# Softmax turns ahead of two score tiles in a row, zero products on all 128 rows, and other load and wait orders, in a fused attention, gating and Fourier-mixing kernel

## The diff under test

The turns of pair `i // 2` stand ahead of both S tiles of the two steps on TensorE, in place of between them. On VectorE both low parts of a pair stand in the even step, ahead of the maximum of that step. The hash of heads 2 and 3 is one step later. The loads of heads 2 and 3 are issued earlier and their rounding is done by VectorE in place of ScalarE. The last head's scaling on GpSimd waits for the gated low parts. In the mixing, the zero product takes all 128 rows in place of 64, the first two channel tiles of the second batch are made in halves that alternate, with finer waits and an earlier turn, and one `add_mixed` stands ahead of `fold_zero`.

```diff
-HASH_1 = 3
+HASH_1 = 4
@@ sync: loads
             stack(1)
+            load_qk(2)
+            load_qk(3)
             load_v(0)
             stack_bits(1)
-            load_qk(2)
-            load_qk(3)
             load_v(1)
@@ gpsimd: scale_x
+                if n == NH - 1:
+                    pool.wait_ge(g_lo_ready, 2 * CT)
                 pool.wait_ge(rec_loaded[par], 16 * (slot + 1))
@@ scalar: loop
-                if i % (2 * T) == 8 and 1 < pair + 2 < NPAIR or i == 0:
-                    hi_qk(2 if i == 0 else 2 * (pair + 2))
-                if i % (2 * T) == 10 and 1 < pair + 2 < NPAIR or i == 1:
-                    hi_qk(3 if i == 1 else 2 * (pair + 2) + 1)
+                if i % (2 * T) == 8 and 1 < pair + 2 < NPAIR:
+                    hi_qk(2 * (pair + 2))
+                if i % (2 * T) == 10 and 1 < pair + 2 < NPAIR:
+                    hi_qk(2 * (pair + 2) + 1)
@@ vector
+            def hi_qk(n):
+
+                dve.wait_ge(qk_scaled, n - 1)
+                dve.wait_ge(hashed, n // 2)
+                dve.wait_ge(first_rows, 2)
+                dve.wait_ge(set_loaded[n - 2], set_count(n - 2))
+                dve.tensor_copy(qk_hi[n % 2][:, :], qk_raw[n][:, :]).then_inc(qk_hi_ready, 1)
@@ vector: loop
                     take_sums((i - 4) // 2)
-                if 0 <= i + S_LEAD < UNITS:
-                    maximum(i + S_LEAD)
+                if i == 0:
+                    maximum(S_LEAD)
                 if i % 2 == 0 and 0 <= i < UNITS:
                     turned_lo(i // 2, 0)
-                if i % 2 == 1 and 0 <= i < UNITS:
                     turned_lo(i // 2, 1)
+                if i != 0 and 0 <= i + S_LEAD < UNITS:
+                    maximum(i + S_LEAD)
+                if i in (1, 2):
+                    hi_qk(i + 1)
@@ vector: mixing
             fold_tile(1, 5)
+            add_mixed(0, 2)
             fold_zero(1)
-            for t in range(2, T):
+            for t in range(3, T):
                 add_mixed(0, t)
@@ tensor: loop
             for i in range(FIRST, UNITS):
+                if i % 2 == 0 and 0 < i:
+                    turn_probs(i // 2)
                 if 0 <= i + S_LEAD < UNITS:
                     scores(i + S_LEAD)
-                if i % 2 == 0 and 0 <= i:
-                    turn_probs(i // 2)
+                if i == 0:
+                    turn_probs(0)
@@ tensor: along_channels
-            def along_channels(b, t):
+            def along_channels(b, t, parts=range(CM)):
...
-                for m in range(CM):
+                for m in parts:
                     if t == 0:
-                        pe.wait_ge(seq_lo_ready, 2 * (len(SEQ) * b + 3 + m))
+                        pe.wait_ge(seq_lo_ready, 2 * (len(SEQ) * b + 2 + m) + (1 if b > 0 else 2))
+                    if b > 0 and t == 2:
+                        pe.wait_ge(seq_lo_ready, 2 * len(SEQ) * (b + 1))
...
-                if t == 0:
-                    pe.wait_ge(u0_lo_ready, 2 * (b + 1))
-                pe.matmul(psum[:, bank, 0:NC_], u0t[0:D, t * P:(t + 1) * P], zero_row[0:D, :], start=False, stop=True).then_inc(ch_done, 1)
+                if CM - 1 in parts:
+                    if t == 0:
+                        pe.wait_ge(u0_lo_ready, 2 * (b + 1))
+                    pe.matmul(psum[:, bank, 0:NC_], u0t[:, t * P:(t + 1) * P], zero_row[:, :], start=False, stop=True).then_inc(ch_done, 1)
@@ tensor: mixing
             spectra(1)
-            for t in range(T):
+            for m in range(CM):
+                for t in range(2):
+                    along_channels(1, t, range(m, m + 1))
+            turn_un(0, 0)
+            for t in range(2, T):
                 along_channels(1, t)
```

More of the change, by code:

```diff
@@ L725, in hi_qk @@
                     return
-                if n >= RAWS:
-                    act.wait_ge(qk_loaded[n % RAWS], 16 * (n // RAWS + 1))
-                    act.activation(qk_raw[n % RAWS][0:D, :], qk_raw[n % RAWS][0:D, :], ACT.Copy, scale=SCALE).then_inc(qk_scaled, 1)
+                act.wait_ge(qk_loaded[n % RAWS], 16 * (n // RAWS + 1))
+                act.activation(qk_raw[n % RAWS][0:D, :], qk_raw[n % RAWS][0:D, :], ACT.Copy, scale=SCALE).then_inc(qk_scaled, 1)
                 act.wait_ge(qk_scaled, n - 1)
                 act.wait_ge(hashed, n // 2)
-                if n == 2:
-                    act.wait_ge(first_rows, 2)
                 act.wait_ge(set_loaded[(n - 2) % SETS], set_count(n - 2))
@@ L1516, in spectra @@
                 along_sequence(b, 3)
-            def along_channels(b, t):
[L1520 to L1523, removed]
+            def along_channels(b, t, parts=range(CM)):
+                if 0 in parts:
+                    if b == 0 and t >= 2:
+                        pe.wait_ge(u_step, 2 * (t - 1))
+                    if b > 0:
+                        pe.wait_ge(u_step, 2 * (T * b + t - 2))
                 bank = channel_banks(b, t)
-                for m in range(CM):
+                for m in parts:
                     if t == 0:
-                        pe.wait_ge(seq_lo_ready, 2 * (len(SEQ) * b + 3 + m))
+                        pe.wait_ge(seq_lo_ready, 2 * (len(SEQ) * b + 2 + m) + (1 if b > 0 else 2))
+                    if b > 0 and t == 2:
+                        pe.wait_ge(seq_lo_ready, 2 * len(SEQ) * (b + 1))
                     for a, base, cols in ((0, WB_COS, NC_), (1, WB_SIN, NS_)):
```

## The program it belongs to

```python
q_bits = (einsum('bhsd,dk->bhsk', q, proj) > 0);  k_bits = ...        # 6 sign bits per row
mask = q_bucket[:, :, :, None] == k_bucket[:, :, None, :]
scores = where(mask, (q @ k.T) / sqrt(D), -1e9)                        # B, H, S, D = 2, 8, 768, 64
attn = exp(scores - max) / (sum + 1e-9);  x = (attn @ v)               # to (B, S, 512)
gate = sigmoid(causal_conv5(x, conv_w));  x = (gate * (x @ w_val)) @ w_out
mixed = real(fft(fft(x, axis=1), axis=2));  u = x + mixed
un = (u - mean(u)) / sqrt(var(u) + 1e-6)
out = u + relu(un @ w_ch1) @ w_ch2                                     # 512 -> 2048 -> 512
```

## The kernel as it stood

| what | before |
|---|---|
| median of three runs | 655.6 us |
| the profiled execution, its time / its span | 657.0 us / 655.2 us |
| busy over the span: PE / DVE / ACT / POOL | 96% / 57% / 49% / 33% |
| stretch 100 to 200 us (attention): PE / DVE / ACT busy of 100 us | 97.42 / 87.27 / 85.43 us |
| stretch 344 to 392 us (Fourier mixing): PE / DVE / ACT busy of 48 us | 46.37 / 37.15 / 23.55 us |
| PE waited for ACT `probs` (L760) | 11.2 us in 15 times, longest 3.5 us |
| PE waited for DVE `g_lo` / POOL `qk_lo` / DVE `pq_t_lo` | 1.9 / 1.5 / 1.1 us |
| ACT copy of `half_x` (L778), one | 0.37 us |
| PE clock granted, 16 to 32 us / 32 to 200 us | 0.89 / 1.00 |

### Its profile

One profiled execution on the slowest core, in us unless ns is written; L12 is line 12 of the kernel. 1 busy time (PEld: TensorE's weight loads), 2 busy tenths in 40 slices (PEclk: granted clock), 3 DMA queues, 4 the chain that ended last, 5 costly groups with the idle time before them and its releaser, 6 DMA issues.

```text
span 655.2 us, 10226 instructions
## 1 busy us (share of the span) xinstructions
PE 628.0 (96%) x3684; PEld 577.6 (88%) x3684; DVE 370.9 (57%) x607; ACT 321.6 (49%) x629; POOL 214.6 (33%) x231
## 2 busy tenths in 40 slices
PE   5699999999999999989999999999999999999997
PEld 4589998989898989979988899899999998999996
DVE  6467889889898888795656886212321232221112
ACT  5588889797978798645344643321211121111110
POOL 0724263657565678163136574320000000000000
PEclk9899999999999999989999999999999999999999
DMA  8835565656665533100050530001000100010001
GB/s 206 225 99 158 125 166 117 165 123 164 146 164 126 137 80 107 35 0 1 2 189 5 192 130 1 1 0 49 1 0 0 48 0 0 0 49 1 0 1 48
DMA packets 36841, 50.16 MB, mean 77 GB/s; under 512 B 18304, under 2 KB 20608, under 8 KB 36800
## 3 DMA queue, kind: packets, MB, share of 16 engines
q1 hardware_dynamic: 36720, 49.43, 27.6%
q10 hardware_dynamic: 80, 0.20, 0.1%
HBM read 24.99 MB, written 3.19 MB: 43 GB/s over the span
## 4 chain that ended last, share of the span: by engine, by line
PE 80%; ACT 8%; issue 4%; DVE 3%; DMA 2%; POOL 1%; SPq 1%; ACTq 0%; DVEq 0%; POOLq 0%
PE psum L1323 63%; PE psum L1399 6%; PE psum L1424 4%; ACT probs L760 3%; PE psum L1417 2%; PE psum L1418 2%; DVE g_lo L1092 1%; ACT qk_raw L728 1%; ACT pb_hi L769 1%; PE psum L1547 1%; DMA qk_raw<-in_qk 1%; POOL qk_lo L606 1%; DMA a2k<-hash_bits 0%; PE psum L1535 0%; ACT pc L769 0%
## 5 line engine op out<-in xcount | busy, mean ns | idle before, releaser
L1292 DVE SCALAR_TENSOR_TENSOR h_lo<-psum,h_hi 128x384 fp32r<-128x384 f32 x64 | 35.7, 558 | 170.4 <-ACT h_hi L975 170.4
L975 ACT ACTIVATE h_hi<-psum 128x384 fp32r<-128x384 f32 x64 | 31.5, 491 | 177.2 <-PE psum L1323 177.2
L1030 DVE TENSOR_REDUCE neg_max<-psum 128x1 f32<-128x770 f32 x96 | 91.1, 952 | 8.5 <-PE psum L1323 7.2
L760 ACT ACTIVATE probs<-psum,neg_max 128x768 f32<-128x768 f32 x96 | 86.7, 904 | 4.5 <-DVE neg_max L1030 3.3
L1323 PE MATMUL psum<-a1k,a1q 128*128 128x384 f32 x192 | 77.0, 401 | 11.3 <-ACT probs L760 11.2
L1323 PE MATMUL psum<-unt_hi,w_hi 128*128 (+1 forms) x256 | 87.0, 340 | 0.0
L1323 PE MATMUL psum<-unt_lo,w_hi 128*128 (+1 forms) x256 | 86.2, 337 | 0.0
L1323 PE MATMUL psum<-unt_hi,w_lo 128*128 (+1 forms) x256 | 86.0, 336 | 0.0
L1323 PE MATMUL psum<-w_lo,h_hi 128*128 128x512 f32 x192 | 75.9, 395 | 0.0
L1323 PE MATMUL psum<-w_hi,h_lo 128*128 128x512 f32 x192 | 75.8, 395 | 0.0
L1323 PE MATMUL psum<-w_hi,h_hi 128*128 128x512 f32 x192 | 74.7, 389 | 0.0
(11 more groups left out here) (150 smaller groups left out, 1371.8 us busy)
## 6 DMA issues: line engine op xcount, KB each, us to landing
w_raw<-in_w SPq DMA_DIRECT2D x8, 1024.0 KB, 7.7
qk_raw<-in_qk SPq DMA_DIRECT2D x16, 384.0 KB, 5.3
a1k<-qk_hi SPq DMA_DIRECT2D x31, 192.0 KB, 3.3
a2q<-qk_hi SPq DMA_DIRECT2D x16, 192.0 KB, 3.5
a2k<-qk_lo SPq DMA_DIRECT2D x16, 192.0 KB, 3.8
v<-in_v SPq DMA_DIRECT2D x16, 192.0 KB, 4.3
rec_b<-rec_dram SPq DMA_DIRECT2D x16, 192.0 KB, 3.7
out<-y SPq DMA_DIRECT2D x12, 256.0 KB, 2.1
```

The costliest lines, as they stand in the source:

```text
L760: act.activation(halves(probs[u % PBUF][:, :]), ring("s", u), ACT.Exp, bias=neg_max[:, col:col + 1], accum_out=den[:, col:col + 1]).then_i ...
L975: act.activation(h_hi[:, (j % 2) * HALF:(j % 2 + 1) * HALF], psum[:, j % 2, 0:HALF], ACT.Relu).then_inc(h_hi_ready, 1)
L1030: dve.tensor_reduce(neg_max[:, col:col + 1], psum[:, bank:bank + 2, 0:HALF + 1], AX.XY, ALU.max, negate=True).then_inc(max_done, 1)
L1292: dve.scalar_tensor_tensor(h_lo[:, half], psum[:, j % 2, 0:HALF], 0.0, bits(h_hi[:, half]), ALU.max, ALU.subtract).then_inc(h_lo_ready, 1)
```

## Forecast, written ahead of the run

The prediction took attention as bound by TensorE, with the new VectorE order closing a slower loop. It summed 655.6 us + 25 us net added in attention - 8 us returned elsewhere = 673 us, 8 in 10 between 658 and 685.

## On the chip

The kernel now needs 5.3% more time.

| | before | after |
|---|---|---|
| median of four runs each | 656.13 us (655.25 to 656.92) | 691.25 us (690.8 to 692.61) |
| ratio after / before | | 1.0532, 95% interval 1.0518 to 1.0546 |
| span of the profiled execution | 655.2 us | 689.3 us |
| first product of `values` starts (end of attention for TensorE, but for a remainder) | 261.8 us | 299.7 us |
| from there to the end | 393.4 us | 389.6 us |

The kernel is 5.3% slower. All of it comes from attention (299.7 - 261.8 = 37.9 us later); the rest gives back 3.8 us.

The account below looks back on a forecast made before the run.

Parts of the forecast that it names:

- the main mechanism: Attention: VectorE's even-step maximum behind both low parts closes a wait loop with ScalarE, slower than TensorE; 25 us net added.
- one round of the loop of waits: Attention, ScalarE and VectorE: about 5.4 us a round against TensorE's 4.58, some 0.8 us in 46 pairs, about 37 us.
- what the rest of attention would absorb of it: Attention: hash products and old waits for `probs` absorb part of about 37 us, leaving 25 us net added.
- hash products hidden in the waits: Attention, TensorE: hash products, 2.1 us each time, hide in the waits, though the second S tile waits too.
- old waits that vanish: Attention, TensorE: 6 us of waits for `probs` spread over the later stretch are absorbed.
- The start: Start of the kernel: the change saves 2 us of a 3.5 us wait.
- The stages behind attention: After attention: 4 us from 64-row products, most of 1.1 us waited for `pq_t_lo`, perhaps 1 us for `g_lo`.
- the zero products: Mixing, TensorE: steps of 0.31 us at 64 rows otherwise 0.12; with neighbours 0.35 us, 12 times, 4 us returned.
- the split channel tiles: Mixing: splitting channel tiles saves most of the 1.1 us waited for `pq_t_lo`.
- the wait for `g_lo`: Gate stage: the wait for `g_lo` gives back perhaps 1 us.
- The turns behind the plain float32 products: Attention, TensorE: turns placed there save little, since no gap is seen at the switches before the change.
- The other side: Whole kernel: unseen loop slack, TensorE keeps pace, `probs` waits vanish, all gains count: 642 us; faster by over 0.2%: 0.14.

## Afterwards

### Why the prediction was wrong

The prediction was 673 us, in a range from 658 to 685 us; the measured time was 691.25 us. The direction and the main mechanism held. Two terms of the sum were mis-sized and made the miss: one round of the loop of waits that the change closes, and what the rest of attention would absorb of it. The sum said 25 us lost in attention and 8 us returned; the runs show 41.7 us lost to the loop and 6.9 us returned by everything else.

**The cause of the slowdown.** It was said that on VectorE the maximum of the even step now stands behind both low parts, these behind ScalarE's high parts, and these behind an exponential, whose successor needs that maximum, so that a loop between the two engines is slower than TensorE. That is the main cause, and it is shown: with nothing but the maximum put back ahead of the low parts the changed kernel took 649.57 us in place of 691.25, and the kernel before with nothing but VectorE's new order took 699.87 us in place of 656.49. In the trace ScalarE's idle time before exponentials that a maximum ended is 63.4 us, against 3.3 before.

**The round of the loop, the first term that was mis-sized.** For a pair of score tiles it was put at about 5.4 us against TensorE's 4.58; the trace has 5.60 us. The second high part is not what the low parts wait for: the first low part starts when the first high part is done, and the two low parts follow each other, 0.62 + 0.61 + 0.59 = 1.82 us from the first high part's start to the maximum's, where the sum had 1.75. From the start of the maximum to the exponential it is 0.99 us in place of 0.94, and the third high part takes 0.61 us to the next start, not 0.5. In 46 pairs the missing 0.2 us are some 10 us: 46 x 1.02 = 47 us, where 37 were written.

**What would be absorbed, the second.** 12 us were taken off, for hash products hidden in the waits and old waits that vanish. Alone, the loop cost 41.7 us on the changed kernel and 43.4 us on the kernel before, so only 4 to 5 of the 47 us came off. In the steady part of attention nothing came off net: 36 pairs took 223.4 us in place of 185.4, that is 1.05 us more for each. Old waits did vanish there: two of each six pairs had taken about 5.35 us before, and 5.60 is not much more. But the hash did not hide: its pair took 7.98 us, 2.4 us above the others, where before it had taken 6.65, 2.1 above an ordinary one. The second S tile waits for an exponential of the loop, the product with v stands behind that tile, and the next round opens with a copy of that product's result. And once in twelve steps a gate product on VectorE beside GpSimd's work took 2.22 us and held the loop for another 1.1 us. What came off lies in the first pairs: at the 16th exponential the changed kernel was only 2.5 us behind the same kernel with the maximum put back (50.16 and 47.68 us).

**The start.** 2 us were expected from the earlier loads and from the rounding of heads 2 and 3 on VectorE. With the maximum put back the 13th exponential started 6.3 us earlier than before (40.45 in place of 46.74 us), with the loop still 4.1 us earlier. In the changed kernel TensorE was busy for 24.0 us of the first 34 us, against 19.9 before. The wait of 3.54 us for an exponential that stood behind a rounding on ScalarE is gone, and the granted clock from 20 to 34 us is 1.00 in place of 0.88. Timeline of TensorE before, at that wait:

```profile
21.75 0.66 PE L1323 MATMUL psum<-a1k,a1q 128*128 128x384 f32 x1 [3.54 <-ACT probs L760]
```

**The stages behind attention.** 6 us were expected back (4 from the zero products, 1 from the split channel tiles, 1 at the wait for `g_lo`), and 3.8 us came. The zero product itself did as said: a step of 0.12 us in place of 0.31, and none of the longer steps around it. The waits for `pq_t_lo`, 1.1 us, are gone too. On one side this was paid back: TensorE met VectorE there, with new waits of 1.1 and 0.8 us for the transposed low parts and 2.3 us for `y` in place of 0.5, so that the stretch of the twelve zero products fell by 1.7 us only. On the other side the gate stage gave more than 1 us: from the first `output` product to the last of `values` it took 32.5 us in place of 36.4. Before, VectorE's low part of a gate value took 2.32 us at the longest, with GpSimd at work, and TensorE waited 1.95 us for it and then ran at the lower clock. Against this stands a new wait of 1.0 us for `g_lo` in the `output` of the second batch, where there was none. Timeline of TensorE before, behind the wait of 1.95 us:

```profile
287.09 0.50 PE L1323 MATMUL psum<-wa_hi,g_hi 128*128 128x512 f32 x1 [1.95 <-DVE g_lo L1092]
...
288.68 0.63 PE L1323 MATMUL psum<-wa_lo,g_hi 128*128 128x512 f32 x1
289.10 0.63 PE L1323 MATMUL psum<-wa_hi,g_hi 128*128 128x512 f32 x1
```

The products of 512 columns step 0.42 us there, which is the lower level, 1.2 GHz, and 0.23 us elsewhere, at 2.4 GHz. The granted clock from 282.2 to 300 us was 0.90. After, GpSimd waits for the low parts of the first batch, which take 0.55 us, and no wait is seen in the stretch; the granted clock is 1.00. That GpSimd's new wait alone does this was not tried by itself. But the two kernels made by one edit of the kernel before, both without that wait, have the 2.0 us wait of TensorE and `output` products of 0.63 us; the changed kernel and the same with the maximum put back have `output` products of 0.50 us at the longest and no wait in that stretch. The Trainium skill, "SBUF — State Buffer", section "SBUF: two separate sides", has a port pair that a VectorE instruction with two SBUF inputs and a GpSimd instruction that reads SBUF take in turns, each for its whole length; the 2.32 us against 0.55 us here agree with that.

**The turns behind the plain float32 products.** It was said that they save little, as no gap is seen where TensorE goes from one kind of product to the other. That they save little is right: with the maximum put back an ordinary pair took 4.55 us, against 4.58 before, and a period of six pairs 31.2 us, against 30.9. The reading behind it was not: before, the S product behind the plain float32 products steps 0.37 us to the next (161.76 to 162.13 us), where others step 0.18. With the turns in its place this time was not saved but moved: from the plain products to the next start it became 0.86 us in place of 0.68.

**The other side.** The way named for a faster kernel was a loop with unseen slack, at 642 us. The loop had no slack. Without the loop the rest of the change was worth 656.49 - 649.57 = 6.9 us, where 642 us stood for 13 to 14.

### What to carry to other kernels

Before an instruction is moved on an engine that isn't the bottleneck, follow its result around: write the cycle of waits through all engines with one start-to-start time for each member, and compare the round with the bottleneck's period. Two engines that are only 73% and 74% busy can set the pace, as here from 100 to 200 us; what shows it is that each has much idle time that the other ends (63.4 and 50.6 us). When a bottleneck's order is changed, the followers' orders may need a change of their own, and each single place in them counts: here TensorE's new order alone, without the early low part, cost 12.8 us, and the maximum behind the low parts in place of ahead of them cost 41.7 us.

### What the runs showed of the hardware

A product on 64 rows between products on 128 rows made TensorE step 0.31 us to the next one, and products around it step 0.21 to 0.23 us, where all step 0.12 us with 128 rows; products on 96 rows between products on 128 rows stepped 0.18 us for 384 columns like the others, with no such gap. The Trainium skill, "TensorEngine Tiling (Array Packing)", section "Key Properties", says that a change of the tiling mode drains TensorE; the 64-row rows agree.

Behind the plain float32 products with v, TensorE lost some 0.19 us, whichever products followed: with float32r products behind them it lies in the step of the first one (0.37 us in place of 0.18), with turns behind them it lies ahead of the first turn (0.86 us from the start of the four products, in place of 0.68). Behind the turns the first float32r product stepped 0.28 us in place of 0.18. With the turns put right behind the plain float32 products, one of two switches a pair is gone, and 0.03 us of the ordinary pair with it.
